# Splitting the first tails' convolution between TensorE and GpSimd, and reordering the loads and taps of the opening phases

### What is the reference?

```python
# x (4, 4096, 192), weight (8, 7); w_in (192, 2048), w_out (2048, 192), twice
w = exp(weight - max(weight));  w = w / (sum(w) + 1e-9)      # per head
x_pad = six zero rows, then x
x = einsum('hk,bskhg->bshg', w, windows of 7 rows of x_pad)  # 24 features a head
x = x.reshape(16384, 192)
h = x @ w_in1;  x = (h * cos(h)) @ w_out1
h = x @ w_in2;  out = (h * clip(h + 3, 0, 6) / 6) @ w_out2
```

### Which lines change?

The first tails' seven taps are divided: TensorE makes taps 0 to 3 into `acc_tail[1]`, GpSimd taps 4 to 6 into `in_f[L2]` (five instructions, ahead of its weight splits), and VectorE adds the two. The tail blocks of x are issued ahead of most main blocks on both issuing queues, and the first tile's main part is transposed behind the tails instead of before them. The second tile's transposition comes after the first tile's low parts. The third tile's load is issued at piece 8 of the weights instead of piece 12. One of three convolution taps of tile 1 ahead of phase one moves into it, and three of the third tile's fourteen tap steps move from phase three to phase two. A pair of warming matmuls is dropped.

```diff
@@ -16,7 +16,7 @@
 TOK = 512
 LAG = 3
 WARM_BEFORE = 5
-WARM_BEHIND = 3
+WARM_BEHIND = 2
 G_BUFS = 4
 TWO_PI = float(np.float32(2 * np.pi))
 HALF_PI = float(np.float32(np.pi / 2))
@@ -197,6 +197,8 @@
         ones_ready = sem("ones_ready")
         eye_step = sem("eye_step")
         diag_ready = sem("diag_ready")
+        rest_step = sem("rest_step")
+        tails_summed = sem("tails_summed")
         tails_convolved = sem("tails_convolved")
         const_ready = sem("const_ready")
 
@@ -275,16 +277,18 @@
         MAIN, TAIL = 0, 1
         STEPS = [(t, part) for t in range(TAPS) for part in (MAIN, TAIL)]
         STEP_ORDER = [0, 2, 1, 3, 4]
+        PE_TAPS = 4
         DRAIN_SLOT = LAG
         SPLIT_SLOT = SLOTS - 3
         TURN_SLOT = SLOTS - 1
         LAST_TURN = DRAIN_SLOT + 1
-        CONV_BEFORE = 3
-        CONV_FIRST = [3, 3, 4, 5, 7, 7, 7, 7, 7]
-        CONV_SECOND = [0, 0, 0, 0, 0, 0, 0, 0, 0]
-        CONV_THIRD = [0, 3, 6, 9, 11, 14, 14, 14, 14]
+        CONV_BEFORE = 2
+        CONV_FIRST = [2, 2, 3, 4, 5, 7, 7, 7, 7]
+        CONV_SECOND = [0, 0, 0, 1, 1, 1, 1, 1, 3]
+        CONV_THIRD = [3, 5, 7, 9, 10, 12, 14, 14, 14]
+        HALO_SECOND = 1
         CONV = {0: [0, 0, 0, 1, 1, 1, 2, 3, 4], 1: [4, 6, 8, 10, 11, 14, 14, 14, 14]}
-        TWIN_1, TAIL_1, LOW_TAIL_1, HIGH_1, LOW_1 = 1, 2, 3, 4, 5
+        TWIN_1, TAIL_1, LOW_TAIL_1, HIGH_1, LOW_1 = 1, 2, 2, 4, 5
         LAST_LOWER = [(0, MAIN, 6), (0, TAIL, 4), (1, TAIL, 4), (1, MAIN, 6), (2, TAIL, 4), (2, MAIN, 6)]
         LAST_UPPER = [(-1, TAIL, 3), (0, MAIN, 6), (1, MAIN, 6), (0, TAIL, 4), (2, MAIN, 6), (1, TAIL, 4), (2, TAIL, 4)]
         TURNS = 19
@@ -299,7 +303,7 @@
 
         def diagonal(t):
 
-            return oT[:, t * P:(t + 1) * P] if t < 4 else sum_tail[:, (t - 4) * P:(t - 3) * P]
+            return oT[:, t * P:(t + 1) * P]
 
         def chunk_of(buf, q, half):
 
@@ -403,9 +407,10 @@
                                  chip_block(o_blk, o_blk_tail, b)).then_inc(o_stored, 16)
 
             sp.dma_start(w_soft[:, :], weight).then_inc(w_loaded, 16)
-            load_main(0, range(2))
+            load_main(0, range(1))
             for b in range(P // BLK, BLOCKS_D):
                 sp.dma_start(chip_block(x_in, o_blk_tail, b), dram_block(x_blocks, 1, b)).then_inc(x_tail_loaded, 16)
+            load_main(0, range(1, 2))
             for n in range(2):
                 load_piece(n)
             sp.wait_ge(x_turned, 1)
@@ -413,7 +418,7 @@
             for n in range(2, LOADED_FIRST):
                 load_piece(n)
             for n in range(LOADED_FIRST, len(PIECES)):
-                if n == 12:
+                if n == 8:
                     load_x(2)
                 sp.wait_ge(wlo_done, before_in_buffer(n) + 1)
                 load_piece(n)
@@ -660,10 +665,10 @@
 
                 pe.wait_ge(x_tail_turned, 2)
                 pe.wait_ge(halo_ready, 2)
-                for t in range(TAPS):
+                for t in range(PE_TAPS):
                     pe.wait_ge(diag_ready, t + 1)
                     last = pe.matmul(acc_tail[1][:, :], diagonal(t), xT_tail[:, t:t + TOK], start=t == 0,
-                                     stop=t == TAPS - 1)
+                                     stop=t == PE_TAPS - 1)
                 last.then_inc(tails_convolved, 1)
 
             UP, LOW = slice(0, DT), slice(DT, P)
@@ -784,24 +789,24 @@
 
             act.wait_ge(const_ready, 1)
             act.activation(unused[:, 1:2], half_pi[:, :], ACT.Exp)
+            for b in range(P // BLK, BLOCKS_D):
+                act.dma_start(chip_block(x_in, x_in_tail, b), dram_block(x_blocks, 0, b)).then_inc(x_tail_loaded, 16)
             for b in range(2, P // BLK):
                 act.dma_start(chip_block(x_in, x_in_tail, b), dram_block(x_blocks, 0, b)).then_inc(x_loaded, 16)
-            for b in range(P // BLK, BLOCKS_D):
-                act.dma_start(chip_block(x_in, x_in_tail, b), dram_block(x_blocks, 0, b)).then_inc(x_tail_loaded, 16)
             act.wait_ge(w_step, 2)
             act.activation(w_soft[:, :], w_soft[:, :], ACT.Exp).then_inc(w_exp, 1)
             act.wait_ge(const_ready, CONSTS)
             act.activation(unused[:, 0:1], half_pi[:, :], ACT.Sin)
             act.wait_ge(taps_ready, 2)
             act.wait_ge(eye_step, 3)
-            for t in range(TAPS):
+            for t in range(PE_TAPS):
                 act.activation(diagonal(t), eye, ACT.Copy, scale=taps[:, TAIL, t:t + 1]).then_inc(diag_ready, 1)
             for n in range(3):
                 weight_high(n)
             act.wait_ge(conv_step, TAPS)
             split_hi(acc[0][:, :], L2)
             weight_high(3)
-            act.wait_ge(tails_convolved, 1)
+            act.wait_ge(tails_summed, 1)
             split_tail(acc_tail[1][0:DT, :], L2)
             act.wait_ge(hi_ready[L2], 2)
             split_twin(in_tail[L2][0:DT, :].bitcast(F32), L2)
@@ -981,7 +986,7 @@
                     else:
                         gated(L2, q, slot, None, True)
                     if ph.convolved is not None:
-                        if q == 0 and (ph.setup == 2 or ph.layer == L1 and ph.setup not in (0, 1)):
+                        if ph.layer == L1 and ph.setup != 0 and q == (HALO_SECOND if ph.setup == 1 else 0):
                             put_halo(ph.convolved)
                         for m in conv_range(ph, q):
                             conv_first(1, m) if ph.setup == 0 else conv_taps(ph.convolved, m)
@@ -1009,8 +1014,8 @@
                     if ph.turned is not None and q == TURN_SLOT:
                         turn_x(ph.turned)
 
+            dve.memset(half_pi[:, :], HALF_PI).then_inc(const_ready, 1)
             dve.memset(in_hi[L1][:, :].bitcast(F32), 1.0).then_inc(ones_ready, 1)
-            dve.memset(half_pi[:, :], HALF_PI).then_inc(const_ready, 1)
             dve.memset(three[:, :], 3.0).then_inc(const_ready, 1)
             dve.memset(halo[:, :, :], 0.0).then_inc(const_ready, 1)
             dve.memset(halo_tail[:, :, :], 0.0).then_inc(const_ready, 1)
@@ -1032,19 +1037,22 @@
             dve.wait_ge(w_step, 5)
             dve.tensor_scalar(w_soft[:, :], w_soft[:, :], w_max[:, 0:1], 1.0 / TWO_PI, ALU.mult,
                               ALU.mult).then_inc(w_step, 1)
-            turn_main(0)
             dve.wait_ge(taps_spread, 1)
             dve.tensor_copy(taps[:, TAIL, :], h_ps[:, 1, 0:TAPS]).then_inc(taps_ready, 1)
             dve.tensor_copy(taps[:, MAIN, :], h_ps[:, 0, 0:TAPS]).then_inc(taps_ready, 1)
             turn_two_tails()
+            turn_main(0)
             dve.wait_ge(taps_ready, 2)
             for t in range(TAPS):
                 conv_first(0, t)
+            dve.wait_ge(tails_convolved, 1)
+            dve.wait_ge(rest_step, 2 * (TAPS - PE_TAPS) - 1)
+            dve.tensor_tensor(acc_tail[1][:, :], acc_tail[1][:, :], in_f[L2][:, :], ALU.add).then_inc(tails_summed, 1)
+            split_low_main(acc[0][:, :], L2, 0)
+            split_low_tail(acc_tail[1][0:DT, :], L2, 0)
             keep_halo(0)
             dve.wait_ge(halo_ready, 4)
             turn_main(1)
-            split_low_main(acc[0][:, :], L2, 0)
-            split_low_tail(acc_tail[1][0:DT, :], L2, 0)
             keep_halo(1)
             for t in range(CONV_BEFORE):
                 conv_first(1, t)
@@ -1110,6 +1118,19 @@
             pool.wait_ge(eye_step, 2)
             pool.affine_select(out=eye, in_=eye, compare_op=ALU.is_ge, fill=0.0, base=0, pattern=[[-1, P]],
                                channel_multiplier=1).then_inc(eye_step, 1)
+            pool.wait_ge(taps_ready, 2)
+            pool.wait_ge(x_tail_turned, 2)
+            pool.wait_ge(halo_ready, 2)
+            for t in range(PE_TAPS, TAPS):
+                src, scalar = xT_tail[:, t:t + TOK], taps[:, TAIL, t:t + 1]
+                rest, more = in_f[L2][:, :], in_f[L1][:, :]
+                if t == PE_TAPS:
+                    pool.tensor_scalar(rest, src, scalar, None, ALU.mult).then_inc(rest_step, 1)
+                    continue
+                pool.wait_ge(rest_step, 2 * (t - PE_TAPS) - 1)
+                pool.tensor_scalar(more, src, scalar, None, ALU.mult).then_inc(rest_step, 1)
+                pool.wait_ge(rest_step, 2 * (t - PE_TAPS))
+                pool.tensor_tensor(rest, rest, more, ALU.add).then_inc(rest_step, 1)
             for n in range(LOW_FIRST):
                 weight_low(n, 0)
```

### Where does the old version spend its time?

One profiled execution on the slowest core, in us unless ns is written; L12 is line 12 of the kernel. 1 busy time (PEld: TensorE's weight loads), 2 busy tenths in 40 slices (PEclk: granted clock), 3 DMA queues, 4 the chain that ended last, 5 costly groups with the idle time before them and its releaser, 6 DMA issues.

```text
span 2244.8 us, 56713 instructions
## 1 busy us (share of the span) xinstructions
PE 2229.0 (99%) x19515; PEld 1837.4 (82%) x19515; DVE 1825.9 (81%) x2503; ACT 1729.7 (77%) x2837; POOL 1509.3 (67%) x1067
## 2 busy tenths in 40 slices
PE   9999999999999999999999999999999999999999
PEld 6778888888888888888888888888888888888887
DVE  7878888888888888888888888888888888888754
ACT  7687777877778877778777787777787777877775
POOL 7876666666666666666666666666666666666664
PEclk9999999999999999999999999999999999999999
DMA  3110000000000000000000000000000000000001
GB/s 96 51 22 16 15 0 14 14 14 14 2 12 14 14 14 11 3 14 14 14 14 0 14 14 14 14 7 7 14 14 14 14 0 14 14 14 7 3 7 23
DMA packets 208557, 33.14 MB, mean 15 GB/s; under 512 B 203137, under 2 KB 207233, under 8 KB 208513
## 3 DMA queue, kind: packets, MB, share of 16 engines
q1 hardware_dynamic: 205344, 32.14, 8.1%
q10 hardware_dynamic: 3168, 0.39, 0.1%
HBM read 19.92 MB, written 12.58 MB: 14 GB/s over the span
## 4 chain that ended last, share of the span: by engine, by line
PE 95%; DVE 2%; ACT 2%; DMA 0%; issue 0%; SPq 0%; POOL 0%; ACTq 0%; DVEq 0%; POOLq 0%
PE h_ps L453 45%; PE acc L460 30%; PE acc_tail L467 20%; ACT g_hi L710 1%; DVE gate L845 0%; PE acc_tail L665 0%; ACT pre L706 0%; DMA blk_tail<-in_x 0%; ACT pre L696 0%; ACT pre L698 0%; DVE pre L834 0%; DVE gate L848 0%; DVE in_f L922 0%; DVE wout L937 0%; POOL g_lo L1071 0%
## 5 line engine op out<-in xcount | busy, mean ns | idle before, releaser
L1071 POOL TENSOR_TENSOR g_lo<-gate,g_hi 128x512 fp32r<-128x512 f32 x1024 | 1469.6, 1456 | 713.0 <-ACT g_hi L710 712.4
L460 PE MATMUL acc<-g_hi,wout 64*128 64x512 f32 x4096 | 1416.9, 386 | 0.0
L460 PEld LDWEIGHTS acc<-g_hi,wout 64*128 64x128 f32 x4096 | 753.4, 184 | 79.5
L453 PE MATMUL h_ps<-in_hi,win_hi 64*128 64x512 f32 x2048 | 792.2, 387 | 6.3 <-DVE gate L845 4.6
L467 PE MATMUL acc_tail<-g_lo,wout 64*128 64x512 f32 x2048 | 791.7, 387 | 0.0
L453 PE MATMUL h_ps<-in_tail,wtail_hi 64*128 64x512 f32 x2048 | 790.7, 386 | 0.5 <-DVE in_tail L958 0.5
L467 PE MATMUL acc_tail<-g_hi,wout 64*128 64x512 f32 x2048 | 791.1, 386 | 0.0
L453 PE MATMUL h_ps<-in_lo,win_hi 64*128 64x512 f32 x2048 | 791.0, 386 | 0.0
L460 PE MATMUL acc<-g_lo,wout 64*128 64x512 f32 x2048 | 790.8, 386 | 0.0
L453 PE MATMUL h_ps<-in_hi,win_lo 64*128 64x512 f32 x2048 | 790.4, 386 | 0.0
L710 ACT ACTIVATE g_hi<-gate 128x512 fp32r<-128x512 f32 x1024 | 623.6, 631 | 119.7 <-DVE gate L848 62.0
(11 more groups left out here) (110 smaller groups left out, 2344.6 us busy)
## 6 DMA issues: line engine op xcount, KB each, us to landing
out_dram<-o_blk SPq DMA_DIRECT2D x128, 64.0 KB, 1.8
x_in<-in_x SPq DMA_DIRECT2D x126, 64.0 KB, 2.2
blk_tail<-in_x SPq DMA_DIRECT2D x62, 64.0 KB, 2.2
out_dram<-blk_tail SPq DMA_DIRECT2D x62, 64.0 KB, 1.8
stage<-in_moe_w_out SPq DMA_DIRECT2D x7, 384.0 KB, 3.2
stage<-in_moe_w_in SPq DMA_DIRECT2D x3, 512.0 KB, 3.9
stage<-in_moe_w_in SPq DMA_DIRECT2D x6, 256.0 KB, 4.2
pre<-in_moe_w_in SPq DMA_DIRECT2D x2, 256.0 KB, 4.6
```

Of the source, the lines that this page charges most:

```text
L453: return pe.matmul(chunk_of(h_ps, q, half), w, x, start=start, stop=stop)
L460: return pe.matmul(acc[pair][:, :], wout[layer][rows, 2 * q + half, cols], g[rows, :], start=start, stop=stop)
L1071: pool.tensor_tensor(chunk_of(g_lo, q, half), chunk_of(gate, q, half), chunk_of(g_hi, q, half).bitcast(F32), ALU.subtract).then_inc(glo_re ...
```

### How fast was the old version?

| | before |
|---|---|
| median of 3 runs | 2245.08 us (2244.89 to 2246.49) |
| the profiled execution's own time | 2246.53 us |
| its span in the trace | 2244.8 us |
| TensorE busy | 2229.0 us, 99% |
| VectorE, ScalarE, GpSimd busy | 1825.9, 1729.7, 1509.3 us |
| matmuls of the two layers in the chain that ended last (L453, L460, L467) | 45%, 30%, 20% |
| TensorE work from 145 to 2230 us | 2085.00 of 2085.00 us |

### Faster or slower?

Run time stayed within half a per cent, down by 0.18%.

| | before | after |
|---|---|---|
| median of 20 runs | 2245.45 us (2244.79 to 2247.66) | 2242.02 us (2240.88 to 2242.76) |
| ratio, 95% interval | | 0.9982 (0.9976 to 0.9989) |
| span of the profiled execution | 2244.8 us | 2240.3 us |
| matmul records from 145 to 2230 us | 18400 in 2085.00 us | 18400 in 2085.00 us |

The kernel is 3.4 us faster, a little under 0.2%, where 7.3 us were forecast; its time lies at the upper end of the forecast range (2242.0 us). The steady part did not change: all of the difference arises before 135 us. The profiled executions took 2246.53 and 2241.99 us. That of the kernel before is 1.1 us above its median, so the two traces differ by 4.5 us and the medians by 3.4 us.

What follows compares the result with a forecast made beforehand. TensorE streams without a gap in the steady part, so only its waits in the first 135 us can be won: start 1.5, third tile 4.6, phase three 1.2, sum 7.3 us, so 2237.8 us, range 2234.0 to 2242.0 us.

Steps and rivals of the forecast that it cites:

- this step: Third tile's load, issued some thirty microseconds earlier: 3.3 us of TensorE stall and an estimated 1.3 us of low clock go, 4.6 us.
- The second part: Behind the third tile's stall: an estimated 1.3 us won as TensorE no longer meets a granted clock of 0.50.
- I count 1.5 us: Start: first tails' sum ready near 15 us instead of 17.5, part given back by later weight loads; 1.5 us won.
- the tails' sum would be ready near 15 us: Start: GpSimd's taps end about 13.4 us, VectorE's main taps near 14 us, then VectorE adds the sums; before, 17.5 us.
- some 4.6 us later: Start: delay of GpSimd's weight splits behind its five tap passes of about 6.4 us.
- its way to slower: Late weights and splits starve phase one, loaded VectorE stalls TensorE, each stall lowers the clock: about 2251 us; slower, chance 0.03.
- I count 1.2 us: Phase three: TensorE, busy 32.26 of 34 us, is held by VectorE; moving three tap passes to phase two wins 1.2 us.
- room: Phase two: VectorE has some room for the three tap passes moved from phase three; no size given.

### Why the forecast of 7.3 us became 3.4 us

**The main cause of the gain is the third tile's load, issued earlier.** Before, SyncE issued it at 54.67 us, behind waits for staging buffers, and in the change at 22.66 us. VectorE idled 4.45 us for it and TensorE 3.3 us. With that one line changed and nothing else, the kernel took 2241.56 us against 2245.68 us: 4.1 us. The prediction had 4.6 us for this step, 3.3 us of stall and 1.3 us for the low clock behind it, and it was right in mechanism and nearly in size. The second part isn't paid in every execution: with the stall still there, but the new start, the profiled run kept a granted clock of 1.00 behind a wait of the same length.

**The main cause of the miss is the step "I count 1.5 us" for the start, where TensorE would give three taps of the first tails to GpSimd.** The new start costs time instead. The change took 2242.02 us; with the old start but the early load and the spread of taps over phases two and three the kernel took 2240.99 us, so the start cost about 1.0 us, and with the new start alone it took 2247.19 us against 2245.68 us. The prediction said that the tails' sum would be ready near 15 us, and VectorE's addition ended at 14.6 us, but the agreement is partly luck: VectorE's own taps ended at 12.5 us, not near 14 us, and it then waited 1.45 us for GpSimd. The prediction took that sum for what TensorE waits for. But TensorE also needs the first weights split, and the splits follow the taps in GpSimd's queue. GpSimd's taps ended at 13.8 us, not 13.4 us, since its multiplications took 1.56 us and not the 1.27 us assumed, and the splits at 16.7 us, not 11.8 us as before. The prediction had this delay ("some 4.6 us later") and charged nothing for it by itself. TensorE idled 5.67 us and started the first layer at 16.79 us, only 0.65 us earlier than in the kernel before (17.44 us; two other kernels with the old start had 18.04 and 18.12 us).

**The idle time also cost the clock.** TensorE restarted at a granted clock of 0.50, 1.2 GHz, and stayed there until about 22 us: 26 matmuls from 17 to 23 us, where kernels with the old start had 31 to 36 and the change with the gap filled had 48. So ScalarE's first conversion started at 21.51 us, no earlier than with the old start (20.96 us in the kernel before, 21.65 and 21.58 us in two others). With 25 pairs of unread matmuls in the gap, and GpSimd's splits as late as ever, the kernel took 2240.65 us: by the medians the clock is worth 1.4 us. The prediction named this only as its way to slower. The Trainium skill, "TensorE: Matmul & The Clock Gate", section "What's actually happening", says that the throttled state is the default and that activity lifts it; the rows at 0.50 behind the idle time agree.

**Giving the three taps to GpSimd was itself the error of the start.** With all else as in the change, but TensorE making all seven taps, the kernel took 2237.62 us, 4.4 us less. The reordered loads weren't at fault: the same late weight pieces were there (ScalarE waited 4.30 us for one, in the change 4.29 us). Three taps cost TensorE 2.74 us at full clock; on GpSimd they took five instructions of 1.26 to 1.56 us, 7.6 us from first to last. Without GpSimd's taps, the rest of the new start (the tails loaded first, the new order of VectorE's work, one tap moved into phase one, one warming pair less) is therefore a gain: 2237.62 us against the 2240.99 us of the old start with the same load and spread, 3.4 us. The runs don't divide it further. Of the 4.4 us, 1.5 us are there at the first conversion and 2.7 us arise in phase one. There, three VectorE casts took 4.40 us in the change and 2.24 us here. These casts aren't tied to GpSimd's taps: with the taps on GpSimd and the gap filled they took 2.04 us in the one traced execution, and with the old start, which gives GpSimd no taps, 3.7 us. So part of the 4.4 us hangs on when a cast meets GpSimd's other work, a matter of hundredths of a us by the rows in the last section. How large this part is wasn't tested.

**The step "I count 1.2 us" for phase three missed by what it left out.** Phase three did shorten by 1.4 us and TensorE's busy time there rose from 32.26 to 33.95 of 34 us. But the "room" that the prediction saw in phase two's VectorE is not in the slot where the first tap went: a weight cast stands there, tap and cast took 2.98 us where the cast alone took 1.46 us, and phase two grew by 1.3 us. Taking the spread out of the change cost 0.7 us, and adding it to the early load alone gained 0.6 us, about half of the 1.2 us.

The sum as measured: 4.1 us from the load, 0.6 us from the spread, 1.0 us lost at the start, 3.7 us in all beside the 3.4 us of the change. As the 1.0 us was found by subtraction, this is no check of it; the remaining 0.2 us is the difference between two medians of the kernel before (2245.68 and 2245.45 us). The new start measured by itself lost 1.5 us.

### What carries over to other kernels?

When work moves to an engine that seems idle, look at what stands behind it in that engine's queue: here the first weights' splits, which TensorE needed more than it needed three taps gone. Price TensorE's idle time with the slower clock that follows it, and give it unread matmuls to do where a wait can't be avoided. Judge room by the slot, not by the busy share of the phase; and look for a single late load first, since here that one line alone gained 4.1 us and the whole change 3.4 us.

### What did the runs show of the hardware?

- The same wait need not cost the same clock. Before, TensorE idled 3.3 us from about 61 us and then had 0.50 from 66 to 68 us; with the new start and the late load the longest wait was 3.2 us, and 65 to 70 us stood at 1.00. The kernel before spread over 2244.3 to 2247.74 us in 29 runs; whether this clock is behind the spread isn't shown. The Trainium skill, "TensorE: Matmul & The Clock Gate", section "What's actually happening", says that how long the slow stretch at a kernel's start lasts varies from run to run; these two traces show the like behind a wait in the middle of a kernel.
- A VectorE cast of 128x1024 took 0.69 us when it started in an idle time of GpSimd (23.35 us, GpSimd's next instruction began at 23.55 us), and 1.80 us when a GpSimd subtraction had begun just before it (25.75 us against 25.79 us). With the gap filled the cast began 0.05 us ahead of the subtraction (24.16 against 24.21 us) and again took 0.69 us, and the subtraction 1.78 us. GpSimd's row of the change, then of the kernel in which TensorE makes all taps:

```profile
25.75 1.28 POOL L1079 TENSOR_TENSOR g_lo<-gate,g_hi 128x512 fp32r<-128x512 f32 x1 [1.60 <-ACT g_hi L715]
```

```profile
23.55 1.63 POOL L1076 TENSOR_TENSOR g_lo<-gate,g_hi 128x512 fp32r<-128x512 f32 x1 [1.18 <-ACT g_hi L714]
```

  The cast's extra 1.1 us is near the 1.28 us of GpSimd's instruction, and in the second case it is GpSimd's that is drawn out, to 1.63 us. The Trainium skill, "SBUF — State Buffer", section "Who interferes with whom", says that VectorE's copies and casts can run in a mode that uses two ports, that in it they contend with GpSimd for one shared pair of ports, and that whoever issues first has the pair for the whole instruction while the other is blocked; these durations agree. Not every VectorE instruction slows beside GpSimd: the first tile's six tap passes took 4.71 us beside GpSimd's taps in the change, and 4.71 us in the kernel before, where GpSimd made only splits.
